# Attention's scores and state products in four 64x64 tiles, the state's decay moved to ScalarE

## The chip, the cores and the metric

The kernel runs on one core of one Trainium2 chip. The metric is the device time of one execution in microseconds, lower is better. TensorE does the matrix products, VectorE, ScalarE and GpSimd the elementwise work, SyncE starts the transfers.

## The reference

An attention with a decaying state runs over 768 steps, for 4 batches and 8 heads of 48 dimensions; its rows go through a mixture of 8 experts with a capacity limit and then through a squared-ReLU network.

```python
for t in range(S):
    kt, vt, rt = (k[:, :, t], v[:, :, t], r[:, :, t])
    cur = np.einsum('bhd,bhe->bhde', u[None] * kt, vt)
    y[:, :, t] = np.einsum('bhd,bhde->bhe', rt, state + cur)
    state = w[None, :, :, None] * state + np.einsum('bhd,bhe->bhde', kt, vt)
```

The change touches only this part. All of it is float32.

## The kernel before

Attention works in 24 units: 6 chunks of 128 tokens, in each of them the 4 batches (`units(i, last)`, with n = 4i + b). A unit has 8 heads as 4 pairs; of a pair, the first head lies in partitions 0 to 47 and the second in 64 to 111 (`HALF` = 64, `D` = 48, `HD` = 112). VectorE scales keys and queries by powers of the decay (`scale`: `ks`, `rs`). TensorE then does, for a unit n+1, `scores` (keys by queries, 128x128 for each head, into two PSUM banks, one for each half `a`) and `inter` (queries by the state of the batch, into `y_ps`). Both use the 64-row halves of the array, with 48 rows in use, 128 weight columns and 128 moving columns. Of `inter`'s 128 columns 48 are the state's; the others write space that later products add to or nobody reads. For this the state's tile has P - D spare columns behind it.

Behind `inter` TensorE turns the finished row of unit n-1 (`turn`), adds the masked scores times values of unit n (`back`), makes the own term of n+1 (`own_term`), the gate's logits of n-1 (`gate`) and the state's update of n+1 (`state_update`). `back`, `own_term` and `gate` use 64 weight columns at a time, and `state_update` 48, so two column tiles of the array; `turn` uses the whole array.

VectorE's order in a unit is `mask` (n+1), `scale` (n+2), `rows` (n), `state_sum` (n+1). `state_sum` is the decay and the update at once, in four operations, one for each pair, as each pair has its own decay for each partition:

```python
for p in range(PAIRS):
    c = slice(p * D, (p + 1) * D)
    done = dve.scalar_tensor_tensor(out=state[b][:, c], in0=state[b][:, c], scalar=w_chunk[:, p:p + 1],
                                    in1=u_ps[0:HD, c], op0=ALU.mult, op1=ALU.add)
```

ScalarE's order is `turned_y` (n-1: the turned row out of PSUM, for which `gate` waits), `own_copy`, `gated`, `own_values` (eight products of 48 columns), and in every fourth unit `in_high`, the rounding of one 128x1024 weight tile. The orders are written out by hand; each engine waits on semaphores that count units. GpSimd clears the states at the start and prepares `kn` and `rk`.

Of the kernel before, what the change touches and what calls it, by code (L numbers as in the profile page):

```python
# [23 lines left out]
B, H, S, D = 4, 8, 768, 48  # L24
P = 128
# [8 lines left out]
PAIRS = H // 2  # L34
PD = 2 * D
HALF = 64
HD = HALF + D
# [20 lines left out]
N_TABLE_KPOW = 12  # L58
# [45 lines left out]
def build(nc, tt_d, nn_d, w_d, u_d, wg_d, we_d, m2_d, out_d):  # L104
    f32, f32r, bf16, i32 = mybir.dt.float32, mybir.dt.float32r, mybir.dt.bfloat16, mybir.dt.int32
    ALU, ACT, AX = mybir.AluOpType, mybir.ActivationFunctionType, mybir.AxisListType
# [3 lines left out]
    with ctx:  # L110
# [3 lines left out]
        def sb(name, shape, dt, where=ctx):  # L114
            return where.enter_context(nc.sbuf_tensor(name, shape, dt))

        def sem(name):
            return ctx.enter_context(nc.semaphore(name))
# [36 lines left out]
        att = ExitStack()  # L155
        tt = [sb(f"tt{b}", [HD, 2, PAIRS, P], f32, att) for b in range(B)]
        nn = [sb(f"nn{b}", [P, 2, DM], f32, att) for b in range(B)]
        rs = [sb(f"rs{j}", [HD, PAIRS, P], f32, att) for j in range(2)]
        ks = sb("ks", [HD, PAIRS, P], f32, att)
# [2 lines left out]
        own = [sb(f"own{j}", [P, H], f32, att) for j in range(2)]  # L162
        ownv = [sb(f"ownv{j}", [P, DM], f32, att) for j in range(2)]
        am = [sb(f"am{j}", [P, 2, 512], f32, att) for j in range(2)]
        state = [sb(f"state{b}", [HD, PAIRS * D + P - D], f32, att) for b in range(B)]
        yrow = [sb(f"yrow{b}", [P, DM], f32, att) for b in range(B)]
        yT = sb("yT", [P, DM], f32, att)
        w_s = sb("w_s", [HD, PAIRS], f32, att)
# [3 lines left out]
        w_chunk = sb("w_chunk", [HD, PAIRS], f32, att)  # L172
# [49 lines left out]
        sc_ps, y_ps, tr_ps, u_ps = bank[0:2], [banks[:, 2 + 2 * j:4 + 2 * j, :] for j in range(2)], bank[6], bank[7]  # L222
# [10 lines left out]
        table = sem("table")  # L233
# [6 lines left out]
        scores_ready, masked, update_ready = sem("scores_ready"), sem("masked"), sem("update_ready")  # L240
        scaled, own_ready, y_sum, y_ready = sem("scaled"), sem("own_ready"), sem("y_sum"), sem("y_ready")
        rk_ready, own_made, ownv_ready = sem("rk_ready"), sem("own_made"), sem("ownv_ready")
        kn_ready, state_ready = sem("kn_ready"), sem("state_ready")
        yT_sum, yT_ready, logit_sum, logit_ready = sem("yT_sum"), sem("yT_ready"), sem("logit_sum"), sem("logit_ready")
        in_loaded, out_loaded = sem("in_loaded"), [sem(f"out_loaded{j}") for j in range(OUT_TILES)]
        in_hi_ready, in_lo_ready = sem("in_hi_ready"), sem("in_lo_ready")
# [5 lines left out]
        expert_sum, ranks_ready, ids_ready = sem("expert_sum"), sem("ranks_ready"), sem("ids_ready")  # L252
        expert_seen = sem("expert_seen")
        perm_kept = sem("perm_kept")
        pool_held = sem("pool_held")
        gather_sent = sem("gather_sent")
        hot_clear = sem("hot_clear")

# [10 lines left out]
        def is_first(n):  # L269

            return isinstance(n, int) and n == 0

        def turned(q, d):

            return (h_ps[d] if is_first(q) else xt_ps)[:, 0:CAP]
# [93 lines left out]
        def _(pool):  # L369
# [2 lines left out]
            pool.memset(causal[:, :], 1.0).then_inc(made, 1)  # L372
            for b in range(B):
                pool.memset(state[b][:, :], 0.0).then_inc(state_ready, 1)
            pool.wait_ge(made, 3)
            pool.affine_select(out=ident[:, :], in_=ident[:, :], compare_op=ALU.not_equal, fill=1.0, base=0,
                               pattern=[[-1, P]], channel_multiplier=1).then_inc(made, 1)
# [19 lines left out]
            for step, t in RAMPS:  # L397
                last = pool.iota(ramps[:, RAMP_AT[step]:RAMP_AT[step] + t], [[step, t]], base=0, channel_multiplier=0, **iota)
# [113 lines left out]
        def _(act):  # L512
# [5 lines left out]
            def in_high(n):  # L518

                act.wait_ge(in_loaded, 16 * n + 16)  # L520
                cols = bass.ds(n * WT, WT)
                act.activation(m2_hi[:, cols], m2_raw[:, cols], ACT.Copy).then_inc(in_hi_ready, 1)

            def turned_y(n):

                act.wait_ge(yT_sum, n + 1)
                if not is_first(n):

                    act.wait_ge(logit_sum, n)
                act.activation(yT[:, :], tr_ps[:, 0:DM], ACT.Copy).then_inc(yT_ready, 1)  # L530
# [12 lines left out]
            def own_values(i, b):  # L543

                n, j = 4 * i + b, b % 2
                act.wait_ge(own_ready, n + 1)
                act.wait_ge(nn_in[b], 16 * i + 16)
                if not (isinstance(n, int) and n < 2):

                    act.wait_ge(y_ready, n - 1)  # L550
                for h in range(H):
                    cols = slice(h * D, (h + 1) * D)
                    done = act.activation(ownv[j][:, cols], nn[b][:, 0, cols], ACT.Copy, scale=own[j][:, h:h + 1])
                done.then_inc(ownv_ready, 1)

            def units(i, last):
                for b in range(B):
                    n = 4 * i + b
                    end = last and b == B - 1

                    if not is_first(n):
                        turned_y(n - 1)
                        act.wait_ge(logit_sum, n)
                    if not end:
                        own_copy(n + 1, (b + 1) % 2)
                    if not is_first(n):
                        gated(n - 1)
                    if not end:
                        own_values(i + (b + 1) // B, (b + 1) % B)
                    if not last and b == B - 1:  # L570
                        in_high(i + 1)

            own_copy(0, 0)
            own_values(0, 0)
            in_high(0)
            units(0, False)
            with act.Fori(1, NC - 1) as i:
                units(i, False)
# [67 lines left out]
        def _(dve):  # L646
# [62 lines left out]
            def state_sum(i, b):  # L709

                n = 4 * i + b
                dve.wait_ge(update_ready, n + 1)
                dve.wait_ge(inter_done, n + 1)
                for p in range(PAIRS):
                    c = slice(p * D, (p + 1) * D)
                    done = dve.scalar_tensor_tensor(out=state[b][:, c], in0=state[b][:, c], scalar=w_chunk[:, p:p + 1],
                                                    in1=u_ps[0:HD, c], op0=ALU.mult, op1=ALU.add)
                done.then_inc(state_ready, 1)

            def rows(i, b):  # L720

# [401 lines left out]
        def _(pe):  # L1123
# [12 lines left out]
            def scores(i, b):  # L1136

                n, j = 4 * i + b, b % 2
                pe.wait_ge(scaled, n + 1)
                if not is_first(n):  # L1140

                    pe.wait_ge(masked, 2 * n)
                for p in range(PAIRS):
                    for a in range(2):
                        rows = slice(a * HALF, a * HALF + D)
                        last = pe.matmul(sc_ps[a][:, p * P:(p + 1) * P], ks[rows, p, :], rs[j][rows, p, :], start=True, stop=True)  # L1146
                last.then_inc(scores_ready, 1)

            def inter(i, b):

                n, j = 4 * i + b, b % 2
                if not (isinstance(n, int) and n < 2):

                    pe.wait_ge(y_ready, n - 1)
                pe.wait_ge(state_ready, n + 1)
                for p in range(PAIRS):
                    for a in range(2):
                        rows = slice(a * HALF, a * HALF + D)
                        last = pe.matmul(y_ps[j][:, a, p * P:(p + 1) * P], rs[j][rows, p, :], state[b][rows, p * D:p * D + P],  # L1159
                                         start=p == 0, stop=False)  # L1160
                last.then_inc(inter_done, 1)

            def state_update(i, b):
# [156 lines left out]
            for t in range(TT):  # L1320

                pe.wait_ge(gathered[t], 16)
                for d in range(DC):
                    last = pe.transpose(turned(0, d)[:, t * P:(t + 1) * P], xg[:, t, d * P:(d + 1) * P], ident[:, :])
# [154 lines left out]
```

## Time and profile before

| | |
|---|---|
| median of 3 runs | 821.43 us (821.11 to 821.95) |
| the profiled execution | 821.57 us |
| its span | 819.8 us |
| TensorE busy | 777.3 us |
| VectorE busy | 525.7 us |
| ScalarE busy | 321.8 us |
| attention stage | about the first 120 us |

The span runs from the first to the last instruction; the profiled execution's time is 1.77 us longer. Matmuls are pipelined: a matmul's record lasts longer than the array is held by it, so the pace of a group is read from the starts of the groups and not from the length of a record. PE is TensorE's matmuls, PEld its weight loads, DVE is VectorE, ACT ScalarE and POOL GpSimd.

### The profile page before, as it was taken

The numbers are of one execution on the slowest core, as the hardware profiler recorded it, in microseconds if no ns is written. First come the engines' busy times: TensorE is split into PE (matmuls) and PEld (weight loads), VectorE is DVE, ScalarE is ACT, GpSimd is POOL, SyncE is SP. The second block draws the span as 40 slices with busy tenths as digits, with TensorE's granted clock in tenths as the row PEclk, the third lists the DMA queues.
The fourth block names the chain that finished last, engine by engine and source line by source line (L and its number), as shares of the span: only waits on it lengthen the run. The fifth ranks groups of instructions, "written<-read, shape, count | busy, mean of one in ns | idle before, by whom it ended". The sixth has DMA issues, their size and how long they took to land.

```text
span 819.8 us, 19307 instructions
## 1 busy us (share of the span) xinstructions
PE 777.3 (95%) x6994; PEld 743.2 (91%) x6994; DVE 525.7 (64%) x1250; ACT 321.8 (39%) x718; POOL 287.4 (35%) x293
## 2 busy tenths in 40 slices
PE   8999994479999999999999999999999999999996
PEld 6999993278899999999999999999999999999995
DVE  7888885777975794579457945793679326821210
ACT  4556654122542254225422442254235323531332
POOL 8666640100552054205420542063215412621233
PEclk9999996689999999999999999999999999999998
DMA  8788744310320032003100400040004002300000
GB/s 226 232 251 236 234 130 175 114 70 1 113 71 31 0 112 70 29 0 125 57 29 0 148 34 29 0 174 8 29 9 171 2 30 78 106 1 30 0 1 30
DMA packets 22196, 65.27 MB, mean 80 GB/s; under 512 B 3664, under 2 KB 6736, under 8 KB 22160
## 3 DMA queue, kind: packets, MB, share of 16 engines
q1 hardware_dynamic: 19088, 55.34, 21.3%
q0 software_dynamic: 3072, 9.44, 3.3%
q8 instruction: 24, 0.39, 0.2%
q14 instruction: 12, 0.10, 0.0%
HBM read 55.33 MB, written 9.44 MB: 79 GB/s over the span
## 4 chain that ended last, share of the span: by engine, by line
PE 87%; DVE 8%; issue 2%; ACT 1%; DMA 1%; POOL 0%; POOLq 0%; SPq 0%; DVEq 0%; ACTq 0%
PE bank L1332 16%; PE bank L1336 15%; PE bank L1333 15%; PE bank L1390 8%; PE bank L1392 8%; PE bank L1391 8%; PE bank L1146 3%; PE bank L1184 3%; PE bank L1159 3%; PE bank L1213 1%; PE bank L1271 1%; PE bank L1200 1%; PE bank L1221 1%; DVE hot L853 1%; PE bank L1172 1%
## 5 line engine op out<-in xcount | busy, mean ns | idle before, releaser
L492 POOL TENSOR_TENSOR h_lo<-sq,h_hi 128x384 fp32r<-128x384 f32 x128 | 152.3, 1193 | 386.9 <-DVE sq L1053 386.8
L1053 DVE SCALAR_TENSOR_TENSOR sq<-bank,relu 128x384 f32<-128x384 f32 x128 | 70.8, 554 | 127.6 <-ACT relu L615 127.6
L615 ACT ACTIVATE relu<-bank 128x384 f32<-128x384 f32 x128 | 63.0, 492 | 193.5 <-PE bank L1336 174.2
L1390 PE MATMUL bank<-m_hi,h_hi 128*128 128x384 f32 x384 | 132.0, 344 | 1.6 <-DVE m_lo L282 1.6
L1332 PE MATMUL bank<-x_hi,m_hi 128*128 128x384 f32 x384 | 130.0, 339 | 0.4
L1392 PE MATMUL bank<-m_hi,h_lo 128*128 128x384 f32 x384 | 129.6, 338 | 0.0
L1336 PE MATMUL bank<-x_hi,m_lo 128*128 128x384 f32 x384 | 129.5, 337 | 0.0
L1391 PE MATMUL bank<-m_lo,h_hi 128*128 128x384 f32 x384 | 129.4, 337 | 0.0
L1333 PE MATMUL bank<-x_lo,m_hi 128*128 128x384 f32 x384 | 129.0, 336 | 0.0
L609 ACT ACTIVATE h_hi<-bank 128x384 fp32r<-128x384 f32 x64 | 31.5, 492 | 181.8 <-PE bank L1336 181.8
L1045 DVE SCALAR_TENSOR_TENSOR h_lo<-bank,h_hi 128x384 fp32r<-128x384 f32 x64 | 35.4, 554 | 74.2 <-ACT h_hi L609 74.2
L1390 PEld LDWEIGHTS bank<-m_hi,h_hi 128*128 128x128 f32 x384 | 72.2, 188 | 1.9 <-issue 1.9
L1332 PEld LDWEIGHTS bank<-x_hi,m_hi 128*128 128x128 f32 x384 | 72.1, 188 | 1.8 <-DVE x_lo L1073 0.9
L288 DVE TENSOR_TENSOR w_lo<-w_raw,w_hi 128x1024 fp32r<-128x1024 f32 x48 | 73.5, 1536 | 0.4 <-ACT w_hi L586 0.4
L1391 PEld LDWEIGHTS bank<-m_lo,h_hi 128*128 128x128 f32 x384 | 72.3, 188 | 0.0
L1333 PEld LDWEIGHTS bank<-x_lo,m_hi 128*128 128x128 f32 x384 | 72.1, 188 | 0.0
L1392 PEld LDWEIGHTS bank<-m_hi,h_lo 128*128 128x128 f32 x384 | 72.1, 188 | 0.0
L1336 PEld LDWEIGHTS bank<-x_hi,m_lo 128*128 128x128 f32 x384 | 72.1, 188 | 0.0
L1332 PE MATMUL bank<-x_hi,w_hi 128*128 128x384 f32 x192 | 68.2, 355 | 1.2 <-DVE x_lo L1012 1.2
L617 ACT ACTIVATE h_hi<-relu 128x384 fp32r<-128x384 f32 x128 | 67.4, 526 | 4.1
L1336 PE MATMUL bank<-x_hi,w_lo 128*128 128x384 f32 x192 | 68.3, 356 | 0.0
L1333 PE MATMUL bank<-x_lo,w_hi 128*128 128x384 f32 x192 | 65.6, 342 | 0.0
(182 smaller groups left out, 1473.0 us busy)
## 6 DMA issues: line engine op xcount, KB each, us to landing
w_raw<-we_in SPq DMA_DIRECT2D x48, 512.0 KB, 4.6
nn<-nn_in SPq DMA_DIRECT2D x24, 384.0 KB, 3.8
tt<-tt_in SPq DMA_DIRECT2D x44, 192.0 KB, 4.3
m_raw<-m_in SPq DMA_DIRECT2D x12, 512.0 KB, 5.9
x_rows<-yrow SPq DMA_DIRECT2D x24, 192.0 KB, 2.2
tt<-tt_in SPq DMA_DIRECT2D x4, 256.0 KB, 5.7
xg<-x_rows,perm_next POOLq DMA_INDIRECT x24, 5.3
out<-xg,perm_now POOLq DMA_INDIRECT x24, 2.6
```

The lines of the kernel that those rows point to most:

```text
L288: eng.tensor_tensor(w_lo[:, cols], w_raw[j % W_SLOTS][:, :], w_hi[:, cols].bitcast(f32), ALU.subtract).then_inc(w_lo_ready, 1)
L492: pool.tensor_tensor(h_lo[g % 3][:, :], sq[g % 2][:, :], h_hi[g % 3][:, :].bitcast(f32), ALU.subtract).then_inc(lo2_ready, 1)
L615: act.activation(relu[:, :], h_ps[g % 3][:, 0:CAP], ACT.Relu).then_inc(relu_ready, 1)
L617: act.activation(h_hi[g % 3][:, :], relu[:, :], ACT.Square).then_inc(h_hi_ready, 1)
L1045: dve.scalar_tensor_tensor(out=h_lo[g % 3][:, :], in0=h_ps[g % 3][:, 0:CAP], scalar=0.0, in1=h_hi[g % 3][:, :].bitcast(f32), op0=ALU.max, ...
L1053: dve.scalar_tensor_tensor(out=sq[g % 2][:, :], in0=h_ps[g % 3][:, 0:CAP], scalar=0.0, in1=relu[:, :], op0=ALU.max, op1=ALU.mult).then_inc ...
L1332: pe.matmul(out, hi_w, hi_x, start=first, stop=False)
L1333: pe.matmul(out, hi_w, lo_x, start=False, stop=False)
L1336: return pe.matmul(out, lo_w, hi_x, start=False, stop=last)
L1390: pe.matmul(acc_ps[t][:, 0:DM], h_hi[r][:, s], m2_hi[:, c:c + DM], start=first, stop=False)
L1391: pe.matmul(acc_ps[t][:, 0:DM], h_hi[r][:, s], m2_lo[:, c:c + DM], start=False, stop=False)
L1392: last = pe.matmul(acc_ps[t][:, 0:DM], h_lo[r][:, s], m2_hi[:, c:c + DM], start=False, stop=end)
```

## The change

`scores` and `inter` divide their weight columns into two halves of 64, so that each product goes to one of four 64x64 tiles of the array, and `inter` streams 64 columns of the state instead of 128. There are twice as many matmuls in both. The state's tile has fewer spare columns. Before each of the two groups TensorE increments a semaphore, `pe_held`, that nobody waits for. The state's decay becomes `fade`: ScalarE makes `faded`, the state times the decay, for the unit after the next, in four operations behind `own_values`; `state_sum` adds the update to it in one operation over all 192 columns. `faded` has two buffers, cleared at the start, since the first four units have no state yet.

```diff
-        state = [sb(f"state{b}", [HD, PAIRS * D + P - D], f32, att) for b in range(B)]
+        state = [sb(f"state{b}", [HD, PAIRS * D + HALF - D], f32, att) for b in range(B)]
+        faded = [sb(f"faded{j}", [HD, PAIRS * D], f32, att) for j in range(2)]
...
+            for j in range(2):
+                pool.memset(faded[j][:, :], 0.0).then_inc(faded_ready, 1)
...
+            def fade(i, b):
+
+                n, j = 4 * i + b, b % 2
+                act.wait_ge(state_ready, n + B - 1)
+                for p in range(PAIRS):
+                    c = slice(p * D, (p + 1) * D)
+                    done = act.activation(faded[j][:, c], state[b][:, c], ACT.Copy, scale=w_chunk[:, p:p + 1])
+                done.then_inc(faded_ready, 1)
...
                     if not end:
                         own_values(i + (b + 1) // B, (b + 1) % B)
+                    if not last and not (is_first(i) and b < 2):
+                        fade(i + (b + 2) // B, (b + 2) % B)
                     if not last and b == B - 1:
                         in_high(i + 1)
...
             in_high(0)
+            act.wait_ge(table, N_TABLE_KPOW)
             units(0, False)
...
                 dve.wait_ge(inter_done, n + 1)
-                for p in range(PAIRS):
-                    c = slice(p * D, (p + 1) * D)
-                    done = dve.scalar_tensor_tensor(out=state[b][:, c], in0=state[b][:, c], scalar=w_chunk[:, p:p + 1],
-                                                    in1=u_ps[0:HD, c], op0=ALU.mult, op1=ALU.add)
-                done.then_inc(state_ready, 1)
+
+                dve.wait_ge(faded_ready, 2 if isinstance(n, int) and n < B else n - 1)
+                dve.tensor_tensor(state[b][:, 0:PAIRS * D], faded[b % 2][:, :], u_ps[0:HD, 0:PAIRS * D],
+                                  ALU.add).then_inc(state_ready, 1)
...
+                pe.sem_inc(pe_held, 1)
                 for p in range(PAIRS):
                     for a in range(2):
                         rows = slice(a * HALF, a * HALF + D)
-                        last = pe.matmul(sc_ps[a][:, p * P:(p + 1) * P], ks[rows, p, :], rs[j][rows, p, :], start=True, stop=True)
+                        for s in range(0, P, HALF):
+                            last = pe.matmul(sc_ps[a][s:s + HALF, p * P:(p + 1) * P], ks[rows, p, s:s + HALF], rs[j][rows, p, :],
+                                             start=True, stop=True)
...
+                pe.sem_inc(pe_held, 1)
                 for p in range(PAIRS):
                     for a in range(2):
                         rows = slice(a * HALF, a * HALF + D)
-                        last = pe.matmul(y_ps[j][:, a, p * P:(p + 1) * P], rs[j][rows, p, :], state[b][rows, p * D:p * D + P],
-                                         start=p == 0, stop=False)
+                        for t in range(0, P, HALF):
+                            last = pe.matmul(y_ps[j][t:t + HALF, a, p * P:p * P + HALF], rs[j][rows, p, t:t + HALF],
+                                             state[b][rows, p * D:p * D + HALF], start=p == 0, stop=False)
```

## Rows read from the trace of the kernel before

**Rows 1.** The page: the span, and busy time by engine.

```profile
span 819.8 us, 19307 instructions
...
PE 777.3 (95%) x6994; PEld 743.2 (91%) x6994; DVE 525.7 (64%) x1250; ACT 321.8 (39%) x718; POOL 287.4 (35%) x293
```

**Rows 2.** Windows: busy time by engine from 60 to 80 us.

```profile
core 0: us, PE busy (x) PEld busy (x) DVE busy (x) ACT busy (x) POOL busy (x), PEclk, DMA share, GB/s
...
60.00:80.00 20.00, 20.00 (x486) 18.61 (x484) 17.71 (x38) 11.93 (x46) 13.02 (x13) 1.00 0.82 243
```

**Rows 3.** Timeline of one unit, weight loads: start, length, engine, line, operation, tiles.

```profile
99.98 0.97 PEld L1146 LDWEIGHTS bank<-rs,ks 48*128 48x128 f32 x16
...
100.87 0.98 PEld L1159 LDWEIGHTS bank<-state,rs 48*128 48x128 f32 x16
...
101.97 0.31 PEld L1213 LDWEIGHTS bank<-ident,yrow 128*128 128x128 f32 x3
...
102.44 1.01 PEld L1184 LDWEIGHTS bank<-nn,am 128*64 128x64 f32 x32 [0.17 <-issue]
...
103.37 0.55 PEld L1200 LDWEIGHTS bank<-u_pair,rk 112*64 112x64 f32 x16
...
103.84 0.44 PEld L1221 LDWEIGHTS bank<-wg,yT 128*64 128x64 f32 x12
...
104.19 0.45 PEld L1172 LDWEIGHTS bank<-nn,kn 128*48 128x48 f32 x16
...
104.69 0.97 PEld L1146 LDWEIGHTS bank<-rs,ks 48*128 48x128 f32 x16
```

**Rows 4.** Timeline of the same unit, VectorE and ScalarE.

```profile
100.10 0.79 DVE L716 SCALAR_TENSOR_TENSOR state<-state,w_chunk,bank 112x48 f32<-112x48 f32 x4
...
101.19 1.29 DVE L705 TENSOR_TENSOR am<-bank,causal 128x512 f32<-128x512 f32 x2 [0.30 <-PE bank L1146]
...
102.40 1.22 DVE L698 TENSOR_TENSOR ks<-tt,kpow 112x512 f32<-112x512 f32 x1
...
102.55 0.49 ACT L530 ACTIVATE yT<-bank 128x384 f32<-128x384 f32 x1 [0.63 <-PE bank L1213]
...
103.54 0.68 DVE L699 TENSOR_TENSOR rs<-tt,powr 112x512 f32<-112x512 f32 x1
...
104.14 0.54 DVE L727 TENSOR_TENSOR yrow<-bank,ownv 128x384 f32<-128x384 f32 x1
```

**Rows 5.** By source line, matmul records: shortest, median and longest in ns.

```profile
L1127 PE MATMUL bank<-ones x64: 272/417/421, 1.1 to 162.1; 128*128 128x256 bf16 x64
...
L1146 PE MATMUL bank<-rs,ks x16: 272/272/373, 100.0 to 100.9; 48*128 48x128 f32 x16
...
L1184 PE MATMUL bank<-nn,am x32: 222/222/270, 102.4 to 103.4; 128*64 128x64 f32 x32
...
L1200 PE MATMUL bank<-u_pair,rk x16: 170/198/198, 103.4 to 103.8; 112*64 112x2 f32 x16
```

**Rows 6.** Windows: weight loads of L1146 under way where the scores begin.

```profile
99.97:100.05 0.08, 0.07 (x2) 1.00 1.09 256
100.05:100.15 0.10, 0.10 (x4) 1.00 1.46 328
```

**Rows 7.** Timeline of a unit that also rounds a weight tile.

```profile
89.59 0.44 PEld L1221 LDWEIGHTS bank<-wg,yT 128*64 128x64 f32 x12
...
90.63 1.92 ACT L553 ACTIVATE ownv<-nn,own 128x48 f32<-128x48 f32 x8
...
92.45 1.04 ACT L522 ACTIVATE m_hi<-m_raw  x1
...
93.39 0.47 ACT L530 ACTIVATE yT<-bank 128x384 f32<-128x384 f32 x1
...
94.39 0.47 PEld L1221 LDWEIGHTS bank<-wg,yT 128*64 128x64 f32 x12
```

**Rows 8.** GpSimd at the start: the states' memsets by source line; timeline.

```profile
L374 POOL MEMSET state<- x4: 314/314/319, 1.3 to 2.1; 112x272 f32 x4
...
8.86 1.27 POOL L427 TENSOR_TENSOR rk<-tt 112x512 f32<-112x512 f32 x1 [0.63 <-DVE rs L684]
```

More of the change, by code:

```diff
@@ L242, in build @@
         rk_ready, own_made, ownv_ready = sem("rk_ready"), sem("own_made"), sem("ownv_ready")
-        kn_ready, state_ready = sem("kn_ready"), sem("state_ready")
+        kn_ready, state_ready, faded_ready = sem("kn_ready"), sem("state_ready"), sem("faded_ready")
         yT_sum, yT_ready, logit_sum, logit_ready = sem("yT_sum"), sem("yT_ready"), sem("logit_sum"), sem("logit_ready")
@@ L254, in build @@
         perm_kept = sem("perm_kept")
-        pool_held = sem("pool_held")
+        pool_held, pe_held = sem("pool_held"), sem("pe_held")
         gather_sent = sem("gather_sent")
```

## The prediction

> **What bounds the kernel now.** I first read the page: TensorE is busy 95% of the span [rows 1]. The change touches only the attention stage, about the first 120 us, so I asked for busy time by stage: in a stretch of 20 us there TensorE is busy for all 20.00, at full clock, VectorE for 17.71, ScalarE for 11.93 [rows 2]. Then one unit (one chunk of 128 tokens of one batch) in order of time [rows 3]. One sees seven groups of TensorE work that touch each other: scores, state product, turn, back, own term, gate, state update. From one unit's scores to the next one's it is 104.69 - 99.98 = 4.71 us, and the starts of the groups divide it into 0.89, 1.10, 0.47, 0.93, 0.47, 0.35 and 0.50. There are 24 units, so a change of 0.1 us in TensorE's time per unit is worth 2.4 us, and time taken from another engine is worth nothing unless that engine decides.
>
> The other engines' margins are small, however [rows 4]. VectorE's chain from scores to the next scores is: mask from 101.19, keys, queries, done at 103.54 + 0.68 = 104.22, for scores that start at 104.69. Its loop is thus about 4.28 us long (104.22 and 0.04 for the handover, less 99.98), 0.43 short of the unit. The decayed state's four operations (0.79 us) are in the same unit but are off this chain.
>
> **What one float32 matmul costs.** Each matmul of the code is two records here, each with its own weight load: 16 for the 8 of the scores. One record with 128 moving columns lasts 272 ns, exactly as long as the shortest bfloat16 one with 256 columns; one with 64 columns lasts 222 [rows 5]. So a float32 record streams about two cycles per column: 256 cycles, 107 ns at 2.4 GHz, for 128 columns. Sixteen of them are 1.71 us of stream, but the scores occupy 0.89. **Two streams therefore already run at once**, one in each 64-row half of the array, and there is no idle half for the change to fill. Per record the scores and state product take 0.89/16 = 56 ns. The groups with 64 weight columns take 0.93/32 = 29 ns (back), 0.47/16 = 29 ns (own term, with 2 moving columns) and 0.35/12 = 29 ns (gate) [rows 3]; weight loads pace those, since almost nothing is streamed in the last two.
>
> **The change, part by part.**
>
> *Scores.* 16 records become 32, each with 64 weight columns and still 128 moving columns. Total streaming per tile quarter is unchanged: 32 x 107 / 4 = 0.85 us if four streams always run at once, so at best this edit gains 0.04. If only two run at once, it is 32 x 107 / 2 = 1.71, with the pace of before (56 ns a record) 1.79. Which of them? The code issues both records of a matmul one behind the other, and both need the same tile. If issue is strictly in order, the second waits until the first has streamed, and everything behind it waits too, also where its tile is free; then it is always "second record of one, first record of the next": two at once, however many tiles there are. The trace shows such holding: when the scores begin, the array has been emptied, yet only two weight loads go out before 100.05, and the next two, for the other half of the array, follow in the next tenth of a microsecond [rows 6]. Were halves served independently, they would go out together. In two-tile groups this costs nothing; with four tiles it halves the gain that was meant, and the matmuls have doubled in number. I take 1.79: **+0.90 us a unit**. Low bound: 0.85 (-0.04).
>
> *State product.* Also 32 records, but the moving columns fall from 128 to 64: 53 ns of stream each. By the pace of the back group, with the same two sizes, they take 32 x 29 = 0.93. Before, 16 x 56 = 0.89, and the other 0.21 of its 1.10 is the array emptying before the turn [rows 3]; that shortens by half a stream, 0.05. Sum **-0.01**, say 0. Low bound: four streams and loads at once, 0.47 instead of 0.93, so -0.47.
>
> *TensorE's new holding increments* are two sequencer instructions a unit whose waits are long satisfied in steady state (queries ready 0.43 us ahead); the queue runs ahead of the array, so I cost them at nothing; if it didn't, up to 0.17 each, the issue gap in front of the back group [rows 3].
>
> *The Trainium skill* says, in "TensorE: Matmul & The Clock Gate", Part 3 (packing small matmuls), that matmuls keep strict program order in start and end and only weight loads are pulled ahead. That speaks against this change, and [rows 6] agrees as far as it goes. [...]
>
> *VectorE.* Four operations over 48 columns (0.79 us) become one over 192. From the mask (1.29/2 = 0.65 us for 512) and the row sum (0.54 for 384) [rows 4], about 0.34. VectorE gains 0.45 a unit, off the chain while TensorE decides: nothing. One further semaphore (the decayed state, made a unit ahead) is always met.
>
> *ScalarE.* Four operations of the form of the own values, eight of which take 1.92 us [rows 7]: 0.96 us a unit more, behind the own values. Counted from the start of a gate's loads (89.59), the own values begin 1.04 later, with the decay behind them they end at 1.04 + 1.92 + 0.96 = 3.92, and the turned row's copy (0.49) at 4.41; the next gate, which needs it, comes at 4.71. An ordinary unit keeps a margin of 0.3. In the five units that also convert a weight tile (1.04 us, [rows 7]) the copy moves from 93.39 to 94.35, ends 94.82, and the gate, which started its loads at 94.39, could not before 94.9: a stall of 0.5, so 2.6 us in five. But this holds only if the unit keeps its length. With scores 0.9 longer, the gate is at 95.3 and the stall is gone. I count 0.
>
> *Start.* Four memsets of the states (314 ns each) lose a quarter of their columns, two of 192 columns are new: GpSimd is some 0.15 us later. It later waits 0.63 for VectorE [rows 8]: hidden. The first state sum is on the start's chain and is 0.45 shorter, once.
>
> **Sum.** (0.90 - 0.01) x 24 = 21.4, less 0.45: +21 us. The profiled execution took 821.57 (span 819.80, 1.77 around it), 0.14 over the median of 821.43: 842.6 for a profile, **842.5 us** for the median. Its own range is 839 (stream pace without the 5% overhead) to 846 (increments seen, start at half clock).
>
> **Rivals.** What a measurement here can tell from no change is about 0.2%, 1.6 us.
>
> *A: streams four at once, loads one after another.* Both groups go at 29 ns a record: 0.93 and 0.93. Per unit +0.04 +0.04 -0.05 = +0.03, in the five units with the conversion +0.5: 19 x 0.04 + 5 x 0.52 = 3.4, 824.8. For it: 29 ns is the pace wherever there are 64 weight columns, however little is streamed. Against: the issue order above.
>
> *B (the other side): loads and streams of all four tiles at once.* The place is the state product: 0.47 less a unit with its shorter ending. The unit would be 4.71 - 0.47 = 4.24, and now VectorE's loop decides: 4.28. ScalarE needs 5.31 in the converting units (gate at 89.59, as 94.39 less 4.80, to 94.9). 19 x (4.28 - 4.71) + 5 x (5.31 - 4.79) = -5.6: 815.8. It decides for faster once the state product is under about 0.77 (that pays ScalarE's 2.6 us and the scores' 0.04). For it: full use of four independent tiles is what geometry allows. Against: [rows 6], and no group in the trace goes under 29 ns with 64 columns.
>
> *C: four tiles interfere so that only one streams.* 32 x 107 = 3.4 us for the scores: 821 + 24 x 2.5, over 880. Nothing supports it but it isn't excluded.
>
> **How the numbers follow.** Forecast 0.60, A 0.18, B 0.12, C 0.02, and 0.08 for mixtures of A and B, in which the state product gains something and ScalarE's stall is partly paid. Faster by over 0.2%: B and most of the mixtures, 0.2. Within 0.2%: 0.07. Slower: 0.73. To hold 8 in 10 the range needs the forecast's own range and A: 822 to 846.
>
> **What would show it.** In the profile after: scores' first load to the state product's first load 1.79 (forecast), 0.93 (A), 0.85 to 0.93 (B). State product to turn 1.1, or about 0.6 (B). Unit length 5.6, 4.75 or 4.28. Two loads at a time at the start of the scores, or four. TensorE's waits for the turned row's copy: none in the forecast, five of 0.5 in A. VectorE's idle time before the mask grows from 0.30 to over 1.5 in the forecast. The forecast is wrong if a tile that is busy does not hold up the matmuls behind it, or if the two records of a matmul don't exclude each other.

## The result, and the profile after

| | before | after |
|---|---|---|
| median of 4 runs each, on the same chip | 821.69 us (821.11 to 824.84) | 841.91 us (832.31 to 843.99) |
| ratio, 95% interval | | 1.0187 [1.0134, 1.0241] |
| profiled execution (span) | 821.57 us (819.8) | 840.88 us (839.1) |
| mean granted clock of TensorE, profiled execution | 0.972 | 0.948 |

The forecast of 842.5 us is met within 0.6 us, but not for its reason, as the profile shows. The ratio on record is smaller than that of the two medians (1.025): by its interval the change costs 11 to 20 us, by the medians 20.2, and the sums in us below go by medians. Ratios and the last table leave out executions over 1.5% above the fastest of the same kernel (two of "first chunk plain", one of "state product only", three of "state product only, decay moved").

The page of the kernel after, its span, busy times and granted clock in 40 slices:

```profile
span 839.1 us, 20894 instructions
...
PE 785.3 (94%) x7762; PEld 749.4 (89%) x7762; DVE 514.9 (61%) x1187; ACT 336.9 (40%) x790; POOL 286.1 (34%) x295
...
PEclk9599999559999999999999999999999999999998
```

Against [rows 1] TensorE is busy 8.0 us longer in a span 19.3 us longer. The last line is the one to read: its second digit, for 21 to 42 us, is 5, half of TensorE's clock (1.2 instead of 2.4 GHz). The kernel before was at half clock in the attention stage for 3.4 us (19.4 to 22.9), and in the routing behind it, as this one is too (the eighth and ninth digit). The whole loss is in attention: the last turned row starts at 126.06 us before and at 145.53 after (+19.5), and from the experts' first product (167.22 and 186.58) to the end it is 652.6 us in both.

Windows of the kernel after, TensorE alone: stretch, busy time (records), granted clock, DMA share, GB/s:

```profile
10.00:20.00 10.00, 6.54 (x189) 0.89 1.04 263
20.00:30.00 10.00, 10.00 (x191) 0.50 0.79 228
...
60.00:80.00 20.00, 18.57 (x526) 0.86 0.61 186
80.00:100.00 20.00, 18.51 (x560) 0.91 0.78 220
100.00:120.00 20.00, 18.51 (x569) 0.91 0.75 216
```

In [rows 2] TensorE was busy for all 20.00 us from 60 to 80, at a clock of 1.00. Now 1.4 to 1.5 us are missing from each such stretch, and the clock is under 1.

**A unit at full clock.** Timeline of the kernel after, to be laid beside [rows 3, 4]:

```profile
97.71 0.86 PEld L1162 LDWEIGHTS bank<-rs,ks 48*64 48x64 f32 x32
...
97.83 0.35 DVE L731 TENSOR_TENSOR state<-faded,bank 112x192 f32<-112x192 f32 x1 [0.60 <-PE bank L1191]
...
98.53 0.61 PEld L1178 LDWEIGHTS bank<-state,rs 48*64 48x64 f32 x32
...
99.20 0.31 PEld L1232 LDWEIGHTS bank<-ident,yrow 128*128 128x128 f32 x3
...
99.56 1.00 ACT L565 ACTIVATE faded<-state,w_chunk 112x48 f32<-112x48 f32 x4
...
99.68 1.01 PEld L1203 LDWEIGHTS bank<-nn,am 128*64 128x64 f32 x32 [0.17 <-DVE am L720]
...
100.46 0.47 ACT L533 ACTIVATE yT<-bank 128x384 f32<-128x384 f32 x1
...
101.00 0.58 PEld L1219 LDWEIGHTS bank<-u_pair,rk 112*64 112x64 f32 x16 [0.30 <-issue]
101.46 0.47 PEld L1240 LDWEIGHTS bank<-wg,yT 128*64 128x64 f32 x12
...
102.34 0.86 PEld L1162 LDWEIGHTS bank<-rs,ks 48*64 48x64 f32 x32
```

Scores to state product: 98.53 - 97.71 = 0.82 us, where 1.79 was forecast and 0.89 was before. State product to turn: 0.67, where it was 1.10. So the two groups take 0.50 us a unit less. The unit is 102.34 - 97.71 = 4.63, only 0.08 shorter: from back to own term it is 1.32 instead of 0.93. ScalarE now makes the decay (1.00 us) ahead of the turned row's copy, which ends at 100.46 + 0.47 = 100.93, and the own term starts at 101.00.

**A unit that also rounds a weight tile.** Same view, around 90 us:

```profile
88.26 1.00 ACT L565 ACTIVATE faded<-state,w_chunk 112x48 f32<-112x48 f32 x4
88.42 1.01 PEld L1203 LDWEIGHTS bank<-nn,am 128*64 128x64 f32 x32 [0.17 <-issue]
...
89.17 1.04 ACT L525 ACTIVATE m_hi<-m_raw  x1
...
90.11 0.47 ACT L533 ACTIVATE yT<-bank 128x384 f32<-128x384 f32 x1
...
90.65 0.58 PEld L1219 LDWEIGHTS bank<-u_pair,rk 112*64 112x64 f32 x16 [1.21 <-issue]
...
91.99 0.86 PEld L1162 LDWEIGHTS bank<-rs,ks 48*64 48x64 f32 x32
...
92.81 1.05 PEld L1178 LDWEIGHTS bank<-state,rs 48*64 48x64 f32 x32
```

Decay, rounding and copy follow each other without a pause on ScalarE, and TensorE's own term waits for the last of them: the last load of back goes out at 89.30 and the next one at 90.65, 1.35 us later. The five gaps of this kind are 1.25 to 1.45 us. At 92.81 the loads of the state product take 1.05 instead of 0.61: the clock has fallen to half, at 92.9 us, 2.2 us after the gap. That happened after three of the five (at 92.9, 113.4 and 133.8 us, for 3.4 us each), and 0.3 us after a gap in the middle of an own term, from 56.63 to 58.44 us, for 6.8 us.

**The start.** Same view, around 15 us:

```profile
14.07 0.66 PEld L1203 LDWEIGHTS bank<-nn,am 128*64 128x64 f32 x18
18.16 0.82 PEld L1203 LDWEIGHTS bank<-nn,am 128*64 128x64 f32 x13 [3.44 <-issue]
...
20.67 1.59 PEld L1162 LDWEIGHTS bank<-rs,ks 48*64 48x64 f32 x32
```

Between the 18th and the 19th load of the back group nothing happens for 3.4 us. There is no semaphore in the middle of a group, and before there was no such gap. Behind it everything takes nearly twice as long (scores' loads 1.59 for 0.86): the clock is at half from 17.8 us, still within the gap, to 41.7, and in that stretch a unit takes 7.61 us. Together these stretches are 41 us, where before had 3.4.

**What the half clock costs.** Each run gives its span and mean granted clock, and with two levels the time at half clock is 2 x (1 - clock) x span. Its median is 46 to 48 us in the three large sets of runs of the kernel before and 89.1 after. Work bound by TensorE takes twice as long there, so about half of the added 41 to 43 us, 21, is lost; the medians differ by 20.2. All the rest of the change (shorter groups, longer waits) nets about -1 us.

### The profile page after: what moved, and what is told of

The parts are those of the page before. It is cut to its first block, busy times and chain, and to the rows that moved or that the text cites. A ratio compares the mean times of both kernels' runs of the same rounds, so it can differ in the third digit from the quotient of the medians.

```text
span 839.1 us, 20894 instructions
## 1 busy us (share of the span) xinstructions
PE 785.3 (94%) x7762; PEld 749.4 (89%) x7762; DVE 514.9 (61%) x1187; ACT 336.9 (40%) x790; POOL 286.1 (34%) x295
## 4 chain that ended last, share of the span: by engine, by line
PE 86%; DVE 7%; issue 3%; POOL 1%; ACT 1%; DMA 0%; POOLq 0%; DVEq 0%; ACTq 0%; SPq 0%
PE bank L1351 15%; PE bank L1355 15%; PE bank L1352 15%; PE bank L1409 8%; PE bank L1411 8%; PE bank L1410 8%; PE bank L1203 4%; PE bank L1162 3%; PE bank L1219 2%; PE bank L1232 2%; PE bank L1178 2%; PE bank L1290 1%; PE bank L1191 1%; PE bank L1240 1%; DVE hot L867 1%
## 5 line engine op out<-in xcount | busy, mean ns | idle before, releaser
L1409 PEld LDWEIGHTS bank<-m_hi,h_hi 128*128 128x128 f32 x384 | 72.2, 188 | 1.9 <-issue 1.9
L1410 PEld LDWEIGHTS bank<-m_lo,h_hi 128*128 128x128 f32 x384 | 72.2, 188 | 0.0
L1351 PE MATMUL bank<-h_hi,w_hi 128*128 128x384 f32 x192 | 64.6, 336 | 0.9 <-DVE h_lo L1059 0.9
```

What stands on the lines that cost most here:

```text
L1351: pe.matmul(out, hi_w, hi_x, start=first, stop=False)
L1409: pe.matmul(acc_ps[t][:, 0:DM], h_hi[r][:, s], m2_hi[:, c:c + DM], start=first, stop=False)
L1410: pe.matmul(acc_ps[t][:, 0:DM], h_hi[r][:, s], m2_lo[:, c:c + DM], start=False, stop=False)
```

## The experiments

Where nothing else is said, an edit starts from the kernel after. Each time is a median, with lowest, highest and number of runs.

**Tiles only.** Before, with the four-tile matmuls alone; the decay is back on VectorE in four operations.

```diff
-                    if not last and not (is_first(i) and b < 2):
-                        fade(i + (b + 2) // B, (b + 2) % B)
```

> Both groups in four tiles, the state's decay and update left on VectorE as before. Theory W (ScalarE's decay stands in front of the turned row's copy, TensorE waits for it 0.3 us in each unit and 1.0 to 1.7 in the converting ones, and these gaps let the clock fall): no such wait, unit 4.3 us bound by VectorE's loop, clock as before, about 813 us. Theory Q (the tiled groups are too quiet for the clock, whatever waits there are): half clock from about 20 to 40 us stays, over 830 us. The theory on record (two streams at once) says 842, but the profile after already shows its step wrong: 32 score records in 0.82 us.

826.91 us (822.15 to 829.38, 10), kernel before 824.30 (819.17 to 828.45, 25), ratio 1.0033 [1.0001, 1.0065]. Not 842: the tiles don't cost the 20 us. Nor is it the 813 that was expected from fewer waits: the time at half clock is 63 us against 48 before. From 58 to 120 us, at full clock, units take 4.25 to 4.66 us. Windows of TensorE:

```profile
40.00:60.00 20.00, 20.00 (x448) 0.61 0.55 162
60.00:80.00 20.00, 19.50 (x641) 1.00 0.84 249
```

With the clock at 1.00, 641 records pass in 20 us; from 40 to 60, without a wait but mostly at half clock, 448. That half clock (38.5 to 55.6 us) begins within a gap in the middle of the scores, from 37.26 to 38.91.

**Decay only.** The matmuls of before in both groups (the scores' edit is shown), the decay as in the kernel after.

```diff
-                        for s in range(0, P, HALF):
-                            last = pe.matmul(sc_ps[a][s:s + HALF, p * P:(p + 1) * P], ks[rows, p, s:s + HALF], rs[j][rows, p, :],
-                                             start=True, stop=True)
+                        last = pe.matmul(sc_ps[a][:, p * P:(p + 1) * P], ks[rows, p, :], rs[j][rows, p, :], start=True, stop=True)
```

> Scores and state product as before, the decay on ScalarE as in the change. Theory W: TensorE's own work is 4.71 us a unit, so ScalarE's chain of 4.6 costs nothing in ordinary units and 0.5 to 0.6 in five: 824 us; if the gaps alone bring the clock down, 830 or more. Theory Q: clock as before, 824.

831.57 us (825.79 to 835.0, 4), ratio to the same before 1.0102 [1.0019, 1.0184]. The decay ahead of the copy is a loss by itself. Timeline, a unit with the rounding:

```profile
60.92 1.01 PEld L1200 LDWEIGHTS bank<-nn,am 128*64 128x64 f32 x32 [0.17 <-issue]
62.61 0.58 PEld L1216 LDWEIGHTS bank<-u_pair,rk 112*64 112x64 f32 x16 [0.68 <-issue]
```

Back to own term is 1.69 instead of 0.93: the five gaps are 0.80 to 0.96 us. The clock stays at 1.00 in this stretch, and the half clock (19 to 32.6 us) lies at the start alone. With both halves of the change TensorE comes earlier to a copy that doesn't, and the gaps grow from 0.8 to 1.35. By the medians the halves cost 2.6 and 7.3 us singly and 20.2 together; by the ratios 2.7, 8.4 and 15.4, and these intervals are too wide to say that the sum is exceeded.

**Decay moved.** The kernel after with the decay right behind the turned row's copy.

```diff
                         turned_y(n - 1)
+                        if not last and not (is_first(i) and b < 3):
+                            fade(i + (b + 1) // B, (b + 1) % B)
...
-                    if not last and not (is_first(i) and b < 2):
-                        fade(i + (b + 2) // B, (b + 2) % B)
```

> As the change, but the decay of the next unit runs right behind the turned row's copy, where ScalarE idles some 1.2 us, not in front of it. Theory W: the wait before the own term goes, unit 4.3 us, clock steady, 812 us. Theory Q: the wait goes but the clock still falls, because the array is still quiet: 825 to 840.

823.98 us (822.42 to 830.67, 10), ratio 1.0019 [0.9985, 1.0052]. Some 18 of the 20 us are gone (14 of 15 by the ratios), with the same work on every engine. Timeline of a unit:

```profile
74.01 0.49 ACT L533 ACTIVATE yT<-bank 128x384 f32<-128x384 f32 x1 [0.26 <-PE bank L1232]
...
74.40 1.00 ACT L565 ACTIVATE faded<-state,w_chunk 112x48 f32<-112x48 f32 x4
...
74.83 0.55 PEld L1219 LDWEIGHTS bank<-u_pair,rk 112*64 112x64 f32 x16
```

The copy now ends at 74.50, 0.33 us ahead of the own term. From 67 to 116 us units take 4.25 to 4.56 us, and the clock from 40 to 120 us is 1.00 throughout. The stall at the start is still there: 14.20 to 17.52 us, and a second at 27.45 to 29.60, with half clock from 17.5 to 24.3 and 31.1 to 38.0.

**State product only.** Tiles in `inter` alone, scores and decay as before; the edit is shown against the kernel before.

```diff
-                        last = pe.matmul(y_ps[j][:, a, p * P:(p + 1) * P], rs[j][rows, p, :], state[b][rows, p * D:p * D + P],
-                                         start=p == 0, stop=False)
+                        for t in range(0, P, HALF):
+                            last = pe.matmul(y_ps[j][t:t + HALF, a, p * P:p * P + HALF], rs[j][rows, p, t:t + HALF],
+                                             state[b][rows, p * D:p * D + HALF], start=p == 0, stop=False)
```

> Only the state product in four tiles, scores and decay as before. Both theories: about 0.45 us a unit less in the state product. W: unit 4.3, 812 us. Q: half of the quiet groups, so the clock falls less often than with both: 815 to 825, between before and the tiles-only run.

827.12 us (820.92 to 835.31, 10), ratio 1.0033 [0.9999, 1.0066]. From 60 to 110 us units average 4.53 us, 0.2 shorter than before, which should have given about 5 us. The half clock took them: 66 us of it. In its profile, the fastest of the ten, a stall in the first chunk's state update (15.38 to 19.15 us) is followed by 6.8 us of it.

**Loads held.** Decay moved, and SyncE issues the third and fourth batch's loads of the first chunk only once the scores have begun, so that fewer transfers run at 14 us.

```diff
+                if b == 2:
+                    sp.wait_ge(scores_ready, 1)
+                if b == 3:
+                    sp.wait_ge(scores_ready, 2)
```

> The decay moved, and the first loads of the third and fourth batch held until TensorE has made the first and the second scores. Theory L (TensorE starves for its own instructions: every four-tile run has a gap of 3.3 to 3.8 us in the middle of a group of unit 0 with no semaphore to wait for, an instruction chunk of 16 KB arrives in it behind a saturated data queue, and the clock halves at its end): the gap near 14 to 18 us shrinks to 1 or 2 us, half-clock time falls from 59 to under 50 us, time 819 to 821. Theory Q (quiet tiles): gap or not, half-clock time stays near 60, time 823 to 825.

827.82 us (821.05 to 831.29, 10), before 821.61 (819.82 to 830.45, 35), ratio 1.0034 [0.9994, 1.0074]. Timeline at the start:

```profile
13.62 0.66 PEld L1207 LDWEIGHTS bank<-nn,am 128*64 128x64 f32 x18
15.27 0.48 PEld L1207 LDWEIGHTS bank<-nn,am 128*64 128x64 f32 x13 [0.98 <-issue]
```

The stall stands at the same 18th load, but lasts 1 us instead of 3.4, so transfers have a share in its length. Others came in its place, at 20.4, 25.9 (2.25 us, in a state product) and 62.8 us, and the clock was at half from 23.9 to 54.6.

**First chunk plain.** Decay moved, the first chunk's scores and state product in the form of before.

```diff
+                        if is_first(i):
+                            last = pe.matmul(sc_ps[a][:, p * P:(p + 1) * P], ks[rows, p, :], rs[j][rows, p, :], start=True, stop=True)
+                            continue
```

> The decay moved, and in the first chunk of each batch (the unrolled code, four scores and four state products and those that prepare unit 4) the two groups are as before; only the loop's and the last chunk's are in four tiles. Theory L: fewer instructions at the start, no gap in the middle of a group, half-clock time as before (47), and the loop's units at 4.4 us instead of 4.71 show: 817 to 819. Theory Q: the clock falls in the loop instead, half-clock time near 60, 824.

823.61 us (817.5 to 830.7, 12; 821.3 without the two that the ratio leaves out), ratio to the last before 0.9978 [0.9939, 1.0017]. The stall in the middle of the group at 14 us is gone. In its place TensorE waits from 15.80 to 19.32 us between two groups (1.9 us before, at the same place), until VectorE has made the queries, one operation of 3.38 us (1.75 before at this place, 0.68 in [rows 4]); why it took so long is not shown. Stalls in the middle of groups now stand at 36 to 54 us, in the first pass of the loop; this kernel first reaches four-tile code at 31.49.

**First chunk plain, decay on VectorE.**

> As the one before, with the state's decay on VectorE as before the change. Theory L: the same 817 to 819, perhaps 1 us more, since VectorE has 0.45 us more to do in a unit and its chain of 4.3 us is near the unit's length. Theory Q: 825 to 827 like the tiles-only run.

827.12 us (820.03 to 830.07, 12), ratio 1.002 [0.9983, 1.0058]. Not the 817 to 819 expected. Up to 28 us there is no half clock; stalls in the middle of groups at 28.94 and 48.66 us (1.5 and 1.9 us) are followed by half clock from 31.3 to 38.1 and 51.8 to 72.2.

**Filler.** Decay moved, with four bfloat16 matmuls on all 128 rows and columns between own term and gate, into a part of a PSUM bank that nobody reads. They are added work that no output needs.

```diff
+                        for _ in range(0 if is_first(n) else 4):
+                            pe.matmul(tr_ps[:, 384:496], ones[:, :], ones[:, 0:112], start=True, stop=True)
```

> The decay moved, and four bfloat16 matmuls over the whole array (128 rows, 128 weight columns, 112 moving columns, results unused) between the own term and the gate of every unit but the first. They cost some 0.2 us a unit at full clock, 4.8 in all. Theory Q: the array is less quiet and the half clock ends sooner, half-clock time at 50 or less, so 823 or less in spite of the added work. Theory L: half-clock time stays at 55 to 65, 828 to 830.

830.61 us (828.39 to 834.13, 10), ratio 1.0079 [1.0045, 1.0114]. Half clock 55.6 us instead of 59.2: hardly less.

**Plain matmuls, longer wait.** Decay only, with four more ScalarE operations ahead of each rounding, whose results nobody reads.

```diff
+                        for p in range(PAIRS):
+                            c = slice(p * D, (p + 1) * D)
+                            act.activation(spare[:, c], powr[:, p % PAIRS, 0:D], ACT.Copy, scale=w_chunk[:, 0:1])
```

> Scores and state product as before, the decay in front of the turned row's copy, and four more operations of that kind (results unused) on ScalarE in each of the five converting units, so that TensorE's wait for the own term there grows from 0.8 to about 1.8 us, longer than the 1.3 in the changed kernel. Theory W (waits of that length bring the clock down whatever the matmuls are): half-clock time about 75 to 90, time 842 or more. Theory Q (it is the short four-tile work between the waits that counts): half-clock time stays near the 55 of the decay-only run, time 831.6 + 5 x 1.0 = 836 to 837.

850.56 us (844.16 to 854.41, 4), before 822.28 (820.0 to 829.38, 17), ratio 1.0311 [1.0254, 1.0369]. The five gaps are 1.70 to 1.86 us, on average 0.91 longer than with the decay alone: 4.6 us more waiting, which cost 19 (850.6 against 831.6; 21 by the distances to each set's before, 17 by the two ratios). Timeline of one gap, and then windows of TensorE around it:

```profile
64.40 1.01 PEld L1204 LDWEIGHTS bank<-nn,am 128*64 128x64 f32 x32 [0.17 <-issue]
...
66.99 0.58 PEld L1220 LDWEIGHTS bank<-u_pair,rk 112*64 112x64 f32 x16 [1.58 <-issue]
```

```profile
64.00:69.00 5.00, 3.53 (x91) 1.00 0.81 238
69.00:82.00 13.00, 13.00 (x162) 0.50 0.53 159
82.00:88.00 6.00, 6.00 (x151) 0.94 0.57 150
```

After a gap at full clock the array runs without a pause and at half clock for 13.6 us (69.1 to 82.7). All five gaps were followed so, for 13.6, 13.6, 3.4, 6.8 and 13.6 us. There are no four-tile matmuls here: the waits alone bring the clock down.

**The change with the filler.** The kernel after with the same four matmuls.

> The changed kernel with four bfloat16 matmuls over the whole array between own term and gate in every unit but the first (results unused), as in the filler run. Theory Q: more work for the array in each unit, half-clock time falls from 89 towards 60, and the time falls below 842 in spite of the 5 to 8 us they take. Theory W: the waits are the same, half-clock time stays at 85 or more, time 848.

842.74 us (839.82 to 851.5, 4), ratio to the same before 1.0264 [1.0196, 1.0332]. Half clock 64.8 us instead of 89.1, with the four such gaps at full clock nearly unchanged (1.26 to 1.45; two were followed by half clock); but 12.6 us of other time came in, so the total is the same.

**State product only, decay moved.** Tiles in `inter` alone, the decay on ScalarE behind the copy.

> The decay moved, state product in four tiles, scores as before: fewer instructions than with both in four tiles, and the part of the change that gains most of the time. Expected 794.5 plus half of the half-clock time; with 50 to 60 of that, 820 to 824, at best equal to before. If theory L alone decided (instruction chunks late), half-clock time would lie between before's 47.5 and the 59 of the decay-moved run.

829.19 us (821.71 to 836.46, 12), ratio 1.0053 [1.0018, 1.0089]. Half clock 66 us, in the attention stage of its profile from 17.8 to 41.7 and 58.7 to 62.2.

**Tile by tile.** Decay moved, with the same 16 matmuls of the scores sorted by tile, so that neighbours in the queue want the same one.

```diff
-                for p in range(PAIRS):
-                    for a in range(2):
-                        for s in range(0, P, HALF):
+                for a in range(2):
+                    for s in range(0, P, HALF):
+                        for p in range(PAIRS):
```

> The decay moved, the scores' matmuls ordered tile by tile (all four pairs in one tile, then the next tile). The prediction's theory (issue strictly in order, a busy tile holds up what is behind it) survives in a weaker form if the order decides the pace: then the scores take 1.7 to 3.4 us at full clock instead of 0.82. If tiles are served independently of the order, they stay at 0.8 to 0.9.

842.9 us, in one run (before 822.28). Timeline of a unit, and a window of TensorE:

```profile
94.40 2.10 PEld L1162 LDWEIGHTS bank<-rs,ks 48*64 48x64 f32 x30
96.37 0.20 PEld L1178 LDWEIGHTS bank<-state,rs 48*64 48x64 f32 x6
96.48 0.24 PEld L1162 LDWEIGHTS bank<-rs,ks 48*64 48x64 f32 x2
...
100.08 1.01 PEld L1162 LDWEIGHTS bank<-rs,ks 48*64 48x64 f32 x13
```

```profile
60.00:80.00 20.00, 19.92 (x499) 1.00 0.66 195
```

The scores occupy TensorE from 94.40 to about 96.4, 2.0 us instead of 0.82, and the unit 5.68. Nothing but the order differs from decay moved. TensorE hardly waits any more (19.92 of 20 us busy), and the clock never leaves 1.00 in the attention stage.

**All of them together.** Medians; "rest" is the median of the run's time less half of its half-clock time, that is, the time at full clock throughout if TensorE decides:

| kernel | us | at half clock | rest |
|---|---|---|---|
| before (the four sets) | 821.6 to 824.3 | 46 to 48 | 799 |
| after | 841.9 | 89 | 798 |
| tiles only | 826.9 | 63 | 795 |
| decay only | 831.6 | 55 | 803 |
| decay moved | 824.0 | 59 | 795 |
| state product only | 827.0 | 66 | 794 |
| loads held | 827.8 | 66 | 795 |
| first chunk plain | 821.3 | 52 | 795 |
| the same, decay on VectorE | 827.1 | 65 | 796 |
| filler | 830.6 | 56 | 803 |
| plain, longer wait | 850.6 | 95 | 804 |
| change and filler | 842.7 | 65 | 810 |
| state product, decay moved | 829.1 | 66 | 796 |
| tile by tile (one run) | 842.9 | 37 | 824 |

The kernels with four tiles and neither the copy's delay nor added work have a rest of 794 to 796 (tile by tile apart): the tiles gain 3 to 5 us of work. The state product alone has all of it; four tiles for the scores add nothing that is seen here. Each of these also spends 5 to 20 us more at half clock, 2 to 10 us of time, and the two roughly cancel. No version is clearly faster than the kernel before; first chunk plain comes nearest, at 0.9978 [0.9939, 1.0017].

## Why the number was right and the reason wrong

**The step that failed** is the scores': "If issue is strictly in order, the second waits until the first has streamed, and everything behind it waits too, also where its tile is free", and hence "I take 1.79". The scores took 0.82, about the low bound of that step (0.85), so the 21 us of the forecast's sum did not arise there. That the time came out at 841.9 all the same is luck. The step was read off two loads before 100.05 and two after [rows 6]. The same place in the kernel after, weight loads in two windows:

```profile
102.33:102.41 0.08, 0.07 (x7) 1.00 1.09 154
102.41:102.50 0.09, 0.09 (x8) 1.00 0.00 0
```

Seven loads are out in the first 0.08 us, not two. They start in fours, 7 ns apart: four, and four more 55 ns later. The matmul records start in fours too, the second four 160 ns behind the first, then four every 109 ns. Tile by tile tells what such a four is, since its first eight records all want one tile. Two loads are under way there in the first 0.08 us (94.40 to 94.48), 55 ns apart; the records start one at a time, the second 160 ns behind the first, then one every 109 ns, and never two together. So the two records of a matmul do exclude each other, as the prediction had it, and the fours are one record for each tile: the first records of four matmuls, then their second ones. A second record that waits for its tile does not hold up the next matmul's first one. The two loads of [rows 6] fit the same pattern, one for each half of the array (in that group everything starts in twos), and not two for one half, as they were read.

What is left of the argument is a hold by a longer row of waiting records. In tile by tile the next tile's first record starts right behind the fifth of the eight that want the tile before (94.905 and 94.899 us), while three still wait, and by that hold the same work takes 2.0 us. The last three of the scores start behind the first ones of the state product, whose tiles are free:

```profile
96.37 0.28 PE L1178 MATMUL bank<-state,rs 48*64 48x64 f32 x3
96.48 0.27 PE L1162 MATMUL bank<-rs,ks 48*64 48x128 f32 x1
```

The Trainium skill has it, in "TensorE: Matmul & The Clock Gate", Part 3 (packing small matmuls), that matmuls keep strict program order in start and end. This trace does not agree on the starts across tiles: the state product stands behind the scores in the code, and its first records start at 96.37, ahead of the scores' last three (96.48, 96.59, 96.70). Nor could the two loads of [rows 6] speak for that rule.

**The state product** took 0.67 to the turn; -0.01 was forecast, -0.43 measured, near the low bound of -0.47. Rival B had the array right: its unit of 4.24 is the 4.63 of the kernel after less the 0.39 that the own term waits, and the shortest units of tiles only and decay moved are 4.25. Its total of 815.8 was 26 us off, because of the next points. Its chance was put at 0.12. (The chances also don't add up as written: forecast, A and C, all slower, are 0.80, where 0.73 stands.)

**ScalarE's stall** was the prediction's own mechanism (0.5 in five units), costed at 0 by the longer scores. Its place was misread. `own_term` of a unit waits on `yT_ready` of the turned row before it, as its code says, since the row's copy has to be out of the way; the prediction had only `gate` wait, which comes 0.47 later. With the gate's 0.5, the 0.47 and the shorter groups the stall is 1.25 to 1.45 us. In the other units, where "a margin of 0.3" was counted, the same 0.47 and shorter groups make it a wait of 0.30 to 0.39. That the copy's delay is the cause is shown by decay moved: same operations, other place, no such wait, 18 us.

**The clock was in no step.** The waits are a few us in sum, and the loss is 20. Of the 0.50 us that the two groups saved in a unit, 0.39 went into the wait. And behind the longer waits the clock fell: after none of the five of 0.80 to 0.96 us (decay only), after three of five of 1.25 to 1.45 (after), and after all five of 1.70 to 1.86 (longer wait). So twice as many matmuls that are half as long didn't slow the array; by being faster than ScalarE they made it wait, and the waits halved its clock. The prediction treated a wait as worth its length.

**The start** was costed at -0.45 us. Instead a stall of 3.3 to 3.8 us stands in the middle of a group of the first chunk in seven of the nine kernels with tiles there (of the first back group, or of a state update where the state product alone has tiles), and of 1.2 us or less in the other two (loads held, tile by tile); kernels with the matmuls of before have none in the middle of a group behind 6 us. No semaphore stands there, and the DMA share is 1.04 (10 to 20 us).

What the traces point to is that TensorE's instructions come late. The profile has a queue named "instruction" whose transfers are of 16 KB, 27 of them in the kernel after and 24 before. In the kernel after one lasts from 15.61 to 16.72 us, within the gap from 14.59 to 18.16, and one from 56.04 to 57.00, at the gap from 56.63 to 58.44. In the eleven kernels with tiles there are 29 gaps of over 0.7 us between 8 and 124 us at places without a semaphore. They last from 0.75 to 3.8 us, and all 29 end 1.2 to 1.6 us after such a transfer has landed, where these come about 5 us apart, so this is no chance. In loads held that transfer lands at 13.89 instead of 16.15 us, and the gap ends at 15.27 instead of 17.52. Such transfers run in the kernels without tiles too, but there nothing waits for them; the four-tile groups have twice as many instructions for the same or less time. With a plain first chunk the stalls moved to just behind the first four-tile code. No edit took them away altogether, so the cause is read from the traces and not tested by itself, nor is its cost measured; neither of the two edits made the kernel surely faster.

**The rest.** VectorE's addition: 0.34 forecast, 0.35 measured. The decay: 0.96 and 1.00. TensorE's increments cost nothing visible. Rival A: 0.03 a unit and 29 ns a load were wrong (a load every 15 ns in the state product), its stall was real but 0.9 short. Rival C did not occur.

**What stays open.** How long the clock stays down (3.4 to 31 us) differs between gaps that look alike. Whether more work in the array between gaps helps is undecided: the filler took 24 us of half clock from the change, and 4 from decay moved. What decides whether a 16 KB transfer comes too late was not isolated, nor what the kernel would take without these stalls. Whether the fall at the start (half clock from 17.8 to 41.7 us in the kernel after) hangs on the stall alone is open as well: the kernel before has a wait of 1.9 us there and 3.4 us of half clock.

## What to carry to other kernels

In front of the engine that decides, price a wait by what the clock does behind it and not by its length, and read the granted clock of a stretch before its busy times. Before adding work to a helper engine, find every instruction of the main engine that waits for what comes behind it, in the code and not by the obvious consumer: here the free slot was one operation further on. A queue in which neighbours use different tiles fills a tiled array; the same matmuls sorted by tile don't. And where shorter matmuls are bought with more instructions, look for gaps in the middle of a group and for the instruction queue's transfers beside them.

## What the runs showed of the hardware that was not expected

- Four float32 matmuls run at once on four 64x64 tiles, one record on each: four records every 109 ns with 128 moving columns and every 58 ns with 64. Weight loads of 64 columns followed each other at 15 ns in the state product, where groups on two column tiles went at 29 [rows 3].
- The order in the queue decides how many tiles work: the same 16 matmuls took 0.82 us with neighbours on different tiles and 2.0 us sorted by tile. Three records waiting for a busy tile did not keep the next tile's first one from starting.
- Idle gaps of TensorE of 1.2 to 1.9 us, between stretches of work at 2.4 GHz: of 27 such gaps between 20 and 145 us in the kernels here, 18 were followed within 3 us by 1.2 GHz, for 3.4 to 31 us, also where the array had no pause in that time. None of the eight of 0.75 to 1.0 us between 20 and 124 us was.
- Gaps of 0.75 to 3.8 us stood in the middle of groups of weight loads, with no semaphore in them, and each ended 1.2 to 1.6 us after a 16 KB transfer of the instruction queue had landed.
